# The up stage of a fused attention and feed-forward kernel: seven-product sums made by ScalarE copies and TensorE, and four plain tiles ahead of them

## The chip, the cores and the metric
One Trainium2 chip, one core. The metric is device time of one execution in microseconds (us), median of three. Engines are named as in the profile: PE (TensorE), DVE (VectorE), ACT (ScalarE), POOL (GpSimd), SP (its queue issues the DMAs).

## The reference
Attention with hashed buckets over q, k, v of (2, 8, 768, 64), then two feed-forward blocks on x of 1536 tokens by 512. The first is the one that matters here:

```python
def _moe_ref(x, w_gate, w_val, w_out):      # w_gate, w_val: 512 x 1536; w_out: 1536 x 512
    g = x @ w_gate
    silu = g * (1.0 / (1.0 + np.exp(-g)))
    val = x @ w_val
    return (silu * val @ w_out).astype(np.float32)
```

The second is x @ w_in (512 x 2048), a leaky relu with alpha, and a product with w_out (2048 x 512).

## The kernel before
After the attention the kernel runs each of two batches b (768 tokens) through an up stage (gate, val and silu(gate) * val), a down stage, and eight blocks of the second feed-forward. Activations lie transposed, features on partitions and tokens on columns, in two halves of 384 (HALF). Every fp32 value is held as hi (rounded to fp32r by ACT or POOL) and lo (the rest, by DVE or POOL), and each product is three matmuls: hi*hi, lo*hi, hi*lo (lines 1786, 1787 and 1788, in the helper product). Each engine runs its own list in the order written; semaphores hold the lists together.

The up stage makes 12 tiles (F1) of 128 features. Tiles 0 and 1 are "plain" (up on PE, L1849): 48 matmuls each, two gate and two val halves, into banks 4f to 4f+3 of PSUM's eight. Their weights come by DMA into w_raw, ACT rounds them (cut_w_hi, L923), POOL makes the low half (cut_w, L794). ACT then applies the sigmoid (L964), DVE multiplies gate and sigmoid (first_gate, L1349) and by val (first_values, L1357; semaphore sf_ok). ACT rounds the result into s_hi (L969) and POOL makes s_lo (L752).

Tiles 2 to 11 are five pairs. A pair, for w=0 (gate) and w=1 (val), is a product of a 256 x 256-by-pieces weight block and the 2 x 2 quarters of x, made with seven products p1 to p7 (42 matmuls instead of 48 per w). The x side needs sums t1 to t4 of quarters (x_sums on DVE, L1365 to 1378: eight instructions of 128x768; rounded by ACT, L976; low halves ut_lo by POOL, L787). The weight side needs sums s1 to s4 (up_sums on POOL, L773 to 780, into one buffer, sums), rounded by ACT (L990, L991 pieces, L997 sums) with low halves by DVE (L1389, L1391 pieces, L1397 sums). The results are c11 = p1+p2 and, by way of u2 = p1+p6 and u3 = u2+p7, c21 = u3+p4, c22 = u3+p5 and c12 = u2+p5+p3. TensorE adds p2 onto p1, p7 onto p6 and p3 onto p5 in the banks; ACT keeps p1 and p5 in SBUF (up_keep, L1007; tile up_kept); DVE makes u2, u3, c21, c22 and c12 with five additions per w (up_sum, L1427). PE's order in a w is UP_ORDER. p2 waits until ACT has kept p1. Gates are L1020 (ACT sigmoid) and L1433 (DVE), results L1446.

SP issues the weight loads in the order of the tiles; each waits until the buffer's last reader is done. The down stage (PE, first row psum<-s_hi,w_hi) needs six s tiles at first and all twelve after two of its chunks.

## Time and profile before

| what | value |
|---|---|
| median of three runs | 850.77 us (850.51 to 851.02) |
| the profiled execution | 851.22 us |
| its span, first to last instruction | 849.14 us |
| its mean granted TensorE clock | 0.977 |
| up stage of the first batch | 263.59 to 376.38 us |
| up stage of the second batch | 555.41 to 666.55 us |

Times in the views are microseconds from the span's start. In a timeline row the figures are start, duration, engine, line, operation, output and inputs, count, and in brackets the idle time ahead and what ended it. Consecutive matmuls overlap in their rows: the distance between starts is the rate, the duration is not.

### The profile page before, as it was taken

How to read it: one execution, taken by the hardware profiler on the slowest of the kernel's cores; microseconds unless marked ns; L12 is line 12 of the kernel's file. 1: busy time of each engine (PE TensorE's matmuls, PEld its weight loads, DVE VectorE, ACT ScalarE, POOL GpSimd, SP SyncE). 2: the span in 40 equal slices, each digit the busy share in tenths (PEclk: the TensorE clock that was granted, in tenths of full speed). 3: DMA queues.
4: the chain of work that ended last, by engine and by line, in shares of the span. 5: the costliest groups of instructions: out<-in, count | busy, mean ns of one | idle time of the engine just before them, and what ended most of it. 6: DMA issues, size and time to landing. Idle time of an engine off the chain costs nothing. (4 is left out here: it accounts for less than half of the span.)

```text
span 849.1 us, 12642 instructions
## 1 busy us (share of the span) xinstructions
PE 796.7 (94%) x4460; PEld 740.6 (87%) x4460; DVE 669.8 (79%) x1128; ACT 438.2 (52%) x848; POOL 368.2 (43%) x328
## 2 busy tenths in 40 slices
PE   6999999999999588989999999997988999999998
PEld 5899999999889588889988888897888899888896
DVE  5999999999996799880399788587998416988864
ACT  3888888888793454542343332234554335342241
POOL 3343343344126755544534432265665545352420
PEclk8999999999999699999999999997999999999999
DMA  7864564563301112211313123041212123113102
GB/s 173 199 140 106 130 148 92 114 147 76 69 1 50 50 50 59 61 56 56 93 51 99 50 80 95 1 146 30 73 51 62 53 85 99 51 50 100 50 26 74
DMA packets 98750, 67.87 MB, mean 80 GB/s; under 512 B 31640, under 2 KB 86936, under 8 KB 98688
## 3 DMA queue, kind: packets, MB, share of 16 engines
q1 hardware_dynamic: 97056, 66.67, 30.0%
q8 instruction: 36, 0.59, 0.3%
q10 hardware_dynamic: 1568, 0.39, 0.2%
q14 instruction: 26, 0.21, 0.1%
q0 software_dynamic: 64, 0.00, 0.0%
HBM read 45.10 MB, written 3.15 MB: 57 GB/s over the span
## 5 line engine op out<-in xcount | busy, mean ns | idle before, releaser
L1201 DVE TENSOR_TENSOR pt_lo<-psum,pt_hi 128x384 fp32r<-128x384 f32 x192 | 97.2, 547 | 10.7 <-ACT pt_hi L872 9.6
L872 ACT ACTIVATE pt_hi<-psum 128x384 fp32r<-128x384 f32 x192 | 83.7, 488 | 33.6 <-PE psum L1682 30.9
L898 ACT ACTIVATE prob<-psum,rbias 128x768 f32<-128x768 f32 x96 | 95.8, 998 | 6.8 <-DVE rbias L1216 6.8
L1208 DVE TENSOR_REDUCE negmax<-psum 128x1 f32<-128x768 f32 x96 | 90.9, 947 | 0.0
L1682 PE MATMUL psum<-ident,prob 128*128 128x128 f32 x576 | 82.1, 279 | 8.1 <-ACT prob L898 7.9
L1682 PEld LDWEIGHTS psum<-ident,prob 128*128 128x128 f32 x576 | 63.2, 140 | 22.8 <-ACT prob L898 18.5
L1786 PE MATMUL psum<-w_hi,g_hi 128*128 128x512 f32 x192 | 76.0, 396 | 0.1
L1787 PE MATMUL psum<-w_lo,g_hi 128*128 128x512 f32 x192 | 75.9, 396 | 0.0
L1788 PE MATMUL psum<-w_hi,g_lo 128*128 128x512 f32 x192 | 75.9, 395 | 0.0
L805 POOL TENSOR_TENSOR w_lo<-w_out_raw,w_hi 128x512 fp32r<-128x512 f32 x32 | 43.0, 1365 | 69.1 <-ACT w_hi L1086 69.1
L794 POOL TENSOR_TENSOR w_lo<-w_raw,w_hi 128x1024 fp32r<-128x1024 f32 x18 | 43.5, 2418 | 67.7 <-ACT w_hi L923 67.7
L1764 PE MATMUL psum<-pt_hi,vs 128*128 128x384 f32 x192 | 66.6, 347 | 0.5 <-DVE o_sum L1247 0.3
L1786 PE MATMUL psum<-x_hi,in_hi 128*128 128x384 f32 x144 | 51.1, 355 | 15.1 <-DVE sf L1357 9.6
L1764 PE MATMUL psum<-pt_lo,vs 128*128 128x384 f32 x192 | 64.7, 337 | 0.0
L1788 PE MATMUL psum<-s_hi,w_lo 128*128 128x384 f32 x192 | 64.5, 336 | 0.0
L1787 PE MATMUL psum<-s_lo,w_hi 128*128 128x384 f32 x192 | 64.5, 336 | 0.0
L1786 PE MATMUL psum<-s_hi,w_hi 128*128 128x384 f32 x192 | 64.5, 336 | 0.0
L752 POOL TENSOR_TENSOR s_lo<-sf,s_hi 128x768 fp32r<-128x768 f32 x24 | 48.3, 2031 | 25.9 <-ACT s_hi L969 25.9
L1740 PE MATMUL psum<-ka,qa 128*128 128x384 f32 x192 | 56.8, 377 | 0.2 <-DVE kb L1307 0.2
L1788 PE MATMUL psum<-x_hi,in_lo 128*128 128x384 f32 x144 | 49.9, 347 | 0.0
L1787 PE MATMUL psum<-x_lo,in_hi 128*128 128x384 f32 x144 | 49.8, 346 | 0.0
L1743 PE MATMUL psum<-kb,qb 76*128 76x384 f32 x192 | 49.2, 337 | 0.0
(213 smaller groups left out, 2292.5 us busy)
## 6 DMA issues: line engine op xcount, KB each, us to landing
w_out_raw<-moe_w_out SPq DMA_DIRECT2D x32, 256.0 KB, 3.0
w_raw<-moe_w_in SPq DMA_DIRECT2D x32, 256.0 KB, 3.7
w_raw<-moe_w_gate SPq DMA_DIRECT2D x24, 256.0 KB, 3.3
w_raw<-moe_w_val SPq DMA_DIRECT2D x24, 256.0 KB, 3.3
w_raw<-moe_w_out SPq DMA_DIRECT2D x32, 192.0 KB, 2.7
ka<-tk_hi SPq DMA_DIRECT2D x30, 192.0 KB
raw_k<-k SPq DMA_DIRECT2D x16, 192.0 KB, 3.2
raw_v<-v SPq DMA_DIRECT2D x8, 384.0 KB, 3.4
```

The costliest lines, as they stand in the source:

```text
L752: nc.gpsimd.tensor_tensor(s_lo[:, f, :].rearrange("p (h n) -> p h n", h=2), sf[:, row], s_hi[:, f, :].rearrange("p (h n) -> p h n", h=2).b ...
L872: nc.scalar.activation(pt_hi[:, at // GROUP % 2, 3 * hf:3 * hf + 3, t_cols(t)], u.rearrange("p (k n) -> p k n", k=3), ACT.Copy).then_inc(h ...
L898: nc.scalar.activation(prob[:, g % 2, :].rearrange("p (h n) -> p h n", h=2), psum[:, s0:s0 + 2, 0:HALF], ACT.Exp, bias=rbias[:, u, 0:1], s ...
L1201: nc.vector.tensor_tensor(pt_lo[part], u.rearrange("p (k n) -> p k n", k=3), pt_hi[part].bitcast(fp32), ALU.subtract).then_inc(lo_ok, 1)
L1208: nc.vector.tensor_reduce(negmax[:, u, 0:1], psum[:, s0:s0 + 2, 0:HALF], AX.XY, ALU.max, negate=True).then_inc(max_ok, 1)
L1682: ins = nc.tensor.transpose(u[:, n * P:n * P + P], tile, ident[:, :])
L1740: nc.tensor.matmul(psum[:, s0 + hf, 0:HALF], qa[:, slot, t_cols(t)], ka[:, slot, half(hf)], start=True, stop=False)
L1743: ins = nc.tensor.matmul(psum[:, s0 + hf, 0:HALF], qb[0:76, slot, t_cols(t)], kb[0:76, slot, half(hf)], start=False, stop=True)
L1764: ins = nc.tensor.matmul(psum[:, OUT_BANK, 0:HALF], vs[:, hd // 2 % 2, hd % 2, kt, :], part[:, n % 2, kt, :], start=kt == 0 and part is pt_hi,
L1786: nc.tensor.matmul(dst, ah, bh, start=first and n == 0, stop=False, skip_group_check=onto)
L1787: nc.tensor.matmul(dst, ah, bl, start=False, stop=False, skip_group_check=onto)
L1788: ins = nc.tensor.matmul(dst, al, bh, start=False, stop=last and n == len(pairs) - 1, skip_group_check=onto)
```

## The change
Four plain tiles instead of two (UP_PLAIN), the third and fourth in the banks and buffers of the first two; four pairs instead of five. The first pair's gate pieces get a place of their own (gate_hi, gate_lo), t1 gets one too, and the weight sums of val use w2_out_raw, so there are two buffers of sums. PE's order is now p1, p5, p6, p2, p7, p3, p4. ACT copies p1 into the bank where p6 is then added (giving u2), u2 into the bank where p3 is added, u3 into the bank where p4 is added (giving c21), and p5 into SBUF (up_copy). DVE adds p5 twice: c22 = u3 + p5 and c12 = u2 + p3 + p5. In the lists of ACT, DVE and POOL the work at the start of the stage is in another order.

```diff
-UP_PAIRS = F1 // 2
-UP_ORDER = ["p1", "p6", "p2", "p4", "p5", "p7", "p3"]
-UP_SUMS = ["u2", "u3", "c21", "c22", "c12"]
-UP_TILES = ["c11", "c21", "c22", "c12"]
-UP_BANKS = {"p1": 0, "p2": 0, "c11": 0, "p5": 1, "p3": 1, "c12": 1, "p6": 2, "p7": 2, "c22": 2, "p4": 3, "c21": 3}
-S_TILES = 2 + 4 * (UP_PAIRS - 1)
-UP_SPLIT = 2 * (UP_PAIRS - 1)
+UT_ORDER = ["t2", "t3", "t4", "t1"]
+UP_PAIRS, FIRST_PAIR = F1 // 2, UP_PLAIN // 2
+UP_ORDER = ["p1", "p5", "p6", "p2", "p7", "p3", "p4"]
+UP_COPIES = ["p1", "p5", "u2", "u3"]
+UP_SUMS = ["c22", "c12"]
+UP_TILES = ["c11", "c22", "c12", "c21"]
+UP_BANKS = {"p1": 0, "p2": 0, "c11": 0, "p3": 1, "c12": 1, "p6": 2, "p7": 2, "c22": 2, "p5": 3, "p4": 3, "c21": 3}
+S_TILES = UP_PLAIN + 4 * (UP_PAIRS - FIRST_PAIR)
+UP_SPLIT = 2 * (UP_PAIRS - FIRST_PAIR)
...
+        def bank_read(b, i, w, name):
+            if i == FIRST_PAIR:
+                return sf_ok, S_TILES * b + UP_PLAIN - 1 + w
+            if w == 0:
+                return usg_ok, gate_count(b, i - 1, name)
+            return sf_ok, s_count(b, i - 1, name)
...
             for b in range(B):
-                for i in range(1, UP_PAIRS):
+                for f in range(2, UP_PLAIN):
+                    up(b, f, f % 2)
+                for i in range(FIRST_PAIR, UP_PAIRS):
                     up_split(b, i, 0)
                     up_split(b, i, 1)
                 for m in range(KB // 2):
...
             for b in range(B):
-                up_sums(b, 1, 0)
-                for n, src in enumerate((xs[2], xs[0], xs[3])):
+                cut_w(w_count(b, 2), 0)
+                s_lo_row(b, 0, F1 * b + 1, 0)
+                cut_w(w_count(b, 3), 1)
+                up_sums(b, FIRST_PAIR, 0)
+                s_lo_row(b, 1, F1 * b + 2, 1)
+                for n, src in enumerate((xs[2], xs[0], xs[3], xs[1])):
                     x_sum_low(b, n, src)
-                s_lo_row(b, 0, F1 * b + 1, 0)
-                up_sums(b, 1, 1)
-                s_lo_row(b, 1, F1 * b + 2, 1)
-                for i in range(1, UP_PAIRS):
-                    if i > 1:
-                        if b > 0 and i == 5:
-                            pool.wait_ge(stored, 16 * NT * b)
-                        s_lo_pair(b, i - 1)
+                s_lo_row(b, 2, F1 * b + 3, 0)
+                up_sums(b, FIRST_PAIR, 1)
+                s_lo_row(b, 3, F1 * b + 4, 1)
+                for i in range(FIRST_PAIR, UP_PAIRS):
+                    if b > 0 and i == 5:
+                        pool.wait_ge(stored, 16 * NT * b)
                     for w in range(2):
...
+            def up_copy(b, i, w, name):
+                act.wait_ge(uprod_ok, uprod_count(b, i, w, {"u2": "p6", "u3": "p7"}.get(name, name)))
+                if name == "p5":
+                    if b > 0 or i > FIRST_PAIR:
+                        act.wait_ge(ucomb_ok, ucomb_count(b, i, w, "c12") - 4)
+                    dst = up_kept[:, w, :]
+                elif name == "u3":
+                    act.wait_ge(ukeep_ok, copy_count(b, i, w, "p5"))
+                    dst = up_bank(w, "p4")
+                else:
+                    act.wait_ge(*bank_read(b, i, w, "c22" if name == "p1" else "c12"))
+                    dst = up_bank(w, "p6" if name == "p1" else "p3")
+                src = {"u2": "p6", "u3": "p7"}.get(name, name)
+                nc.scalar.activation(dst, up_bank(w, src), ACT.Copy).then_inc(ukeep_ok, 1)
...
             for b in range(B):
-                up_quarters(b, 1, 0)
+                def plain_hi(f):
+                    cut_w_hi(0, CHUNKS * b + f, up_ok, 2 * UP_PLAIN * b + 2 * (f - 1))
                 first_sigmoid(b, 0)
-                up_round_sums(b, 1, 0)
+                plain_hi(2)
+                s_high(0, 0, S_TILES * b + 1)
+                first_sigmoid(b, 1)
+                plain_hi(3)
+                up_quarters(b, FIRST_PAIR, 0)
+                s_high(1, 1, S_TILES * b + 2)
+                up_round_sums(b, FIRST_PAIR, 0)
                 round_xs(b, 0, xs[2], 7)
                 round_xs(b, 1, xs[0], 6)
                 round_xs(b, 2, xs[3], 8)
-                s_high(0, 0, S_TILES * b + 1)
-                first_sigmoid(b, 1)
-                round_t1(b)
-                s_high(1, 1, S_TILES * b + 2)
-                for i in range(1, UP_PAIRS):
-                    up_quarters(b, i, 1)
-                    up_keep(b, i, 0, "p1")
-                    up_round_sums(b, i, 1)
-                    if i > 1:
+                round_xs(b, 3, xs[1], 5)
+                first_sigmoid(b, 2)
+                s_high(2, 0, S_TILES * b + 3)
+                first_sigmoid(b, 3)
+                up_quarters(b, FIRST_PAIR, 1)
+                up_round_sums(b, FIRST_PAIR, 1)
+                for i in range(FIRST_PAIR, UP_PAIRS):
+                    if i == FIRST_PAIR:
+                        up_copy(b, i, 0, "p1")
+                        s_high(3, 1, S_TILES * b + 4)
+                        up_copy(b, i, 0, "p5")
+                        up_copy(b, i, 0, "u2")
+                    else:
+                        s_high_row(b, i - 1, 0)
+                        up_copy(b, i, 0, "p1")
+                        up_round_sums(b, i, 1)
+                        up_copy(b, i, 0, "p5")
+                        up_copy(b, i, 0, "u2")
+                        up_quarters(b, i, 1)
                         s_high_row(b, i - 1, 1)
-                    sigmoid(b, i, "c11")
-                    if i > 1:
-                        s_high_row(b, i - 1, 0)
-                    up_keep(b, i, 0, "p5")
-                    sigmoid(b, i, "c21")
-                    sigmoid(b, i, "c22")
-                    up_keep(b, i, 1, "p1")
-                    sigmoid(b, i, "c12")
+                    up_copy(b, i, 0, "u3")
+                    for name in UP_TILES:
+                        sigmoid(b, i, name)
+                    up_copy(b, i, 1, "p1")
                     if i + 1 < UP_PAIRS:
                         up_quarters(b, i + 1, 0)
+                    else:
+                        cut_w_hi(0, CHUNKS * b + UP_CHUNKS, uprod_ok, 7 * up_at(b, i, 1))
+                    up_copy(b, i, 1, "p5")
+                    up_copy(b, i, 1, "u2")
+                    if i + 1 < UP_PAIRS:
                         up_round_sums(b, i + 1, 0)
-                    else:
-                        cut_w_hi(0, CHUNKS * b + UP_CHUNKS, up_ok, 4 * b + 2)
-                    up_keep(b, i, 1, "p5")
-                cut_w_hi(0, CHUNKS * b + UP_CHUNKS + 1, up_ok, 4 * b + 4)
-                for row in (1, 0):
+                    up_copy(b, i, 1, "u3")
+                cut_w_hi(0, CHUNKS * b + UP_CHUNKS + 1, uprod_ok, 7 * up_at(b, UP_PAIRS - 1, 1))
+                for row in range(2):
                     s_high_row(b, UP_PAIRS - 1, row)
                 for n in range(DOWN_CHUNKS - 2):
                     cut_w_hi(0, CHUNKS * b + UP_CHUNKS + 2 + n, down_ok, 2 * KB * b + n + 1)
...
             def up_sum(b, i, w, name):
-                p1, p5, u2 = (up_kept[:, w, n, :] for n in range(3))
...
+                if name == "c22":
+                    dve.wait_ge(ukeep_ok, copy_count(b, i, w, "u3"))
                 else:
-                    dve.wait_ge(ucomb_ok, ucomb_count(b, i, w, "u2"))
-                    dst, src, other = up_bank(w, "c12"), up_bank(w, "p3"), u2
-                nc.vector.tensor_tensor(dst, src, other, ALU.add).then_inc(ucomb_ok, 1)
+                    dve.wait_ge(uprod_ok, uprod_count(b, i, w, "p3"))
+                    dve.wait_ge(ukeep_ok, copy_count(b, i, w, "p5"))
+                tile = up_bank(w, name)
+                nc.vector.tensor_tensor(tile, tile, up_kept[:, w, :], ALU.add).then_inc(ucomb_ok, 1)
...
             for b in range(B):
-                x_sums(b)
-                up_quarters_low(b, 1, 0)
-                up_sums_low(b, 1, 0)
                 first_gate(b, 0)
                 first_values(b, 0)
+                x_sums(b)
                 first_gate(b, 1)
-                t1_low(b)
                 first_values(b, 1)
-                for i in range(1, UP_PAIRS):
-                    if i > 1:
-                        last_results(b, i - 1)
-                    up_sum(b, i, 0, "u2")
-                    up_quarters_low(b, i, 1)
-                    up_sums_low(b, i, 1)
-                    gate(b, i, "c11")
-                    up_sum(b, i, 0, "u3")
-                    up_sum(b, i, 0, "c21")
+                up_quarters_low(b, FIRST_PAIR, 0)
+                up_sums_low(b, FIRST_PAIR, 0)
+                first_gate(b, 2)
+                first_values(b, 2)
+                first_gate(b, 3)
+                up_quarters_low(b, FIRST_PAIR, 1)
+                up_sums_low(b, FIRST_PAIR, 1)
+                first_values(b, 3)
+                for i in range(FIRST_PAIR, UP_PAIRS):
+                    if i > FIRST_PAIR:
+                        result(b, i - 1, "c21")
+                        up_sums_low(b, i, 1)
+                        up_quarters_low(b, i, 1)
                     up_sum(b, i, 0, "c22")
-                    gate(b, i, "c21")
                     up_sum(b, i, 0, "c12")
-                    gate(b, i, "c22")
-                    gate(b, i, "c12")
-                    up_sum(b, i, 1, "u2")
+                    for name in UP_TILES:
+                        gate(b, i, name)
                     if i + 1 < UP_PAIRS:
                         up_quarters_low(b, i + 1, 0)
+                    result(b, i, "c11")
+                    if i + 1 < UP_PAIRS:
                         up_sums_low(b, i + 1, 0)
-                    result(b, i, "c11")
-                last_results(b, UP_PAIRS - 1)
+                    up_sum(b, i, 1, "c22")
+                    result(b, i, "c22")
+                    up_sum(b, i, 1, "c12")
+                    result(b, i, "c12")
+                result(b, UP_PAIRS - 1, "c21")
...
                 pe.wait_ge(wlo_ok, w_count(b, f))
+                if f > 1:
+                    pe.wait_ge(sf_ok, S_TILES * b + f - 1)
+                s = f % 2
                 for w in range(2):
                     for hf in range(2):
                         if b + f + w + hf == 0:
...
                 a, x = FACTORS[name]
                 pe.wait_ge(uqlo_ok if a[0] == "a" else uslo_ok, up_at(b, i, w) + 1)
-                if i == 1 and w == 0 and x[0] == "t":
...
+                if i == FIRST_PAIR and w == 0 and name == "p5":
+                    pe.wait_ge(utlo_ok, 4 * (b + 1))
+                if name == "p1":
+                    pe.wait_ge(*bank_read(b, i, w, "c11"))
+                elif name == "p5":
+                    pe.wait_ge(*bank_read(b, i, w, "c21"))
+                else:
+                    pe.wait_ge(ukeep_ok, copy_count(b, i, w, {"p6": "p1", "p2": "p1", "p7": "u2", "p3": "u2", "p4": "u3"}[name]))
                 at = piece(a).start
-                onto = name in ("p2", "p3", "p7")
+                onto = name not in ("p1", "p5")
...
                     pe.wait_ge(xlo_ok, X_DONE)
-                up(b, 1)
-                for i in range(1, UP_PAIRS):
+                for f in range(1, UP_PLAIN):
+                    up(b, f)
+                for i in range(FIRST_PAIR, UP_PAIRS):
                     for w in range(2):
                         for name in UP_ORDER:
                             up_product(b, i, w, name)
-                pe.wait_ge(usg_ok, gate_count(b, UP_PAIRS - 1, "c12"))
```

## Rows read from the trace of the kernel before

**Rows 1.** The page, span and busy time (share of the span).

```profile
span 849.1 us, 12642 instructions
...
PE 796.7 (94%) x4460; PEld 740.6 (87%) x4460; DVE 669.8 (79%) x1128; ACT 438.2 (52%) x848; POOL 368.2 (43%) x328
```

**Rows 2.** Timeline, PE: first and last of the up stage's stretches.

```profile
263.59 0.42 PE L1786 MATMUL psum<-x_hi,w_hi 128*128 128x384 f32 x1
...
278.07 0.34 PE L1788 MATMUL psum<-x_hi,w_lo 128*128 128x384 f32 x1
...
376.38 0.34 PE L1786 MATMUL psum<-s_hi,w_hi 128*128 128x384 f32 x1
...
555.41 0.33 PE L1786 MATMUL psum<-x_hi,w_hi 128*128 128x384 f32 x1
...
666.55 0.34 PE L1786 MATMUL psum<-s_hi,w_hi 128*128 128x384 f32 x1
```

**Rows 3.** Waits of PE, 255 to 390 us, then 540 to 690: total, times, longest.

```profile
PE psum L1786 <- ACT up_kept L1007: 9.3, 5, 2.4
PE psum L1786 <- DVE sf L1357: 6.7, 1, 6.7
PE psum L1786 <- DVE val_lo L1397: 1.7, 4, 0.5
...
PE psum L1786 <- DVE sf L1357: 2.9, 1, 2.9
```

**Rows 4.** Stretches: length, busy PE, PEld, DVE, ACT, POOL, PEclk, DMA share, GB/s.

```profile
285.10:294.60 9.50, 7.11 (x21) 6.66 (x22) 5.84 (x7) 5.67 (x9) 7.11 (x6) 0.51 0.00 1
...
335.40:338.90 3.50, 3.50 (x13) 3.50 (x13) 3.40 (x7) 1.94 (x4) 0.05 (x1) 0.51 0.01 2
```

**Rows 5.** Timeline, DVE: additions of x_sums, low halves of weight pieces and sums.

```profile
268.26 5.72 DVE L1365 TENSOR_TENSOR xs<-x_hi,x_lo 128x768 f32<-128x768 f32 x4 [2.84 <-POOL x_lo L657]
273.90 0.95 DVE L1369 TENSOR_TENSOR xs<-xs 128x768 f32<-128x768 f32 x1
...
302.32 0.42 DVE L1391 TENSOR_TENSOR w_lo<-w_raw,w_hi 128x256 fp32r<-128x256 f32 x1
...
309.59 2.07 DVE L1391 TENSOR_TENSOR val_lo<-w_raw,val_hi 128x256 fp32r<-128x256 f32 x1
311.58 2.86 DVE L1397 TENSOR_TENSOR val_lo<-sums,val_hi 128x1024 fp32r<-128x1024 f32 x1
```

**Rows 6.** Timeline, PE and ACT: handoffs of p1 to p2, one covered, one waited for.

```profile
306.42 0.33 PE L1788 MATMUL psum<-x_hi,w_lo 128*128 128x384 f32 x1
...
307.63 0.34 PE L1786 MATMUL psum<-x_hi,w_hi 128*128 128x384 f32 x1
...
306.85 0.49 ACT L1007 ACTIVATE up_kept<-psum 128x384 f32<-128x384 f32 x1
...
316.93 0.48 ACT L1007 ACTIVATE up_kept<-psum 128x384 f32<-128x384 f32 x1
...
317.56 0.41 PE L1786 MATMUL psum<-x_hi,val_hi 128*128 128x384 f32 x1 [1.73 <-ACT up_kept L1007]
...
334.98 0.41 PE L1786 MATMUL psum<-x_hi,val_hi 128*128 128x384 f32 x1 [1.75 <-ACT up_kept L1007]
```

**Rows 7.** POOL by line (ns min/median/max, first and last start), then its timeline.

```profile
L752 POOL TENSOR_TENSOR s_lo<-sf,s_hi x24: 1818/2020/2391, 285.9 to 672.8; 128x768 fp32r<-128x768 f32 x24
...
L794 POOL TENSOR_TENSOR w_lo<-w_raw,w_hi x18: 2392/2401/2665, 372.7 to 705.3; 128x1024 fp32r<-128x1024 f32 x18
...
295.98 0.73 POOL L774 TENSOR_TENSOR sums<-w_raw 128x256 f32<-128x256 f32 x1
...
309.10 4.26 POOL L752 TENSOR_TENSOR s_lo<-sf,s_hi 128x768 fp32r<-128x768 f32 x2 [1.95 <-ACT s_hi L969]
```

**Rows 8.** ACT by line, 263 to 376 us: busy us, mean ns, idle before.

```profile
L969 ACT ACTIVATE s_hi<-sf 128x768 fp32r<-128x768 f32 x10 | 8.4, 836 | 8.0 <-DVE sf L1357 8.0
L997 ACT ACTIVATE val_hi<-sums 128x1024 fp32r<-128x1024 f32 x5 | 5.3, 1054 | 0.0
```

More of the change, by code:

```diff
@@ L437, in up_part @@
         def up_part(b, part, k):
[L439 to L441 removed]
+            if part in UT_ORDER:
+                return tuple(x[:, k, :] for x in ut_tile(UT_ORDER.index(part)))
+            return tuple(x[:, k, :] for x in x_quarter(b, part))
         def piece(name):
@@ L1020, in sigmoid @@
                 nc.scalar.activation(of_tile(expg, name), up_bank(0, name), ACT.Sigmoid).then_inc(usig_ok, 1)
             def s_high_row(b, i, row):
-                s_high(2 * i + row, row, s_count(b, i, "c22" if row else "c12"))
+                s_high(2 * i + row, row, s_count(b, i, "c21" if row else "c12"))
             def round_x2(b, part, k, src):
@@ L1444, in result @@
                 row = int(name[1]) - 1
-                dve.wait_ge(slo_ok, s_rows(b, i - 1, row) if i > 1 else F1 * b + row + 1)
+                dve.wait_ge(slo_ok, s_rows(b, i - 1, row) if i > FIRST_PAIR else F1 * b + UP_PLAIN - 1 + row)
                 nc.vector.tensor_tensor(of_tile(sf, name), up_bank(1, name), of_tile(expg, name),
                                         ALU.mult).then_inc(sf_ok, 1)
-            def last_results(b, i):
-                for name in ("u3", "c21", "c22"):
-                    up_sum(b, i, 1, name)
-                result(b, i, "c21")
-                result(b, i, "c22")
-                up_sum(b, i, 1, "c12")
-                result(b, i, "c12")
             def x2_low(b, part, k, src):
```

155 lines of the change are left out of this document (65 added, 90 removed).

## The prediction

> **What bounds the kernel now.** I read first the busy shares of the page: TensorE (PE) is busy for 94% of the span [rows 1], so only what PE waits for, the clock it gets and the number of its matmuls can move the end. The change touches only the up stage, twice per run, from the first plain product to the first product of the down stage: 263.59 to 376.38 and 555.41 to 666.55 [rows 2], 112.8 and 111.1 us. In there PE issues 504 and 516 matmuls (12 of the first batch's are made earlier, in the attention). At full clock a 384-column matmul follows the last after 0.1734 us (306.42 to 307.63 is seven steps [rows 6]), so these need 87.4 and 89.5 us. 25.4 and 21.6 us are overhead.
>
> PE's waits [rows 3] say where it is: 6.7 us (2.9 in the second batch) between the plain products and the seven-product ones, for DVE's value product; 9.3 us in five waits for ScalarE's (ACT's) kept p1, one per pair of tiles; 1.7 us for the low half of the val sums. The second batch repeats the last two with 9.3 and 1.5. The view by stretches adds the clock [rows 4]: after the join PE is granted 0.51 of full speed, its 1.2 GHz level, for 9.5 us (the second batch repeats it), and once more per batch for 3.5 us. In there a matmul takes 0.32 us instead of 0.1734: some 31 matmuls per batch lose 0.147 us each, 4.6 us.
>
> **PE's own work.** Two more plain tiles cost 2 x 48 = 96 matmuls, the dropped pair saves 14 x 6 = 84. So PE has 12 more per batch, 516 and 528: +2.1 us each, +4.2 in all.
>
> **The pairs.** Now a pair takes 17.42 us (317.56 to 334.98 [rows 6]) for 84 x 0.1734 = 14.57 us of products: the p1 wait of w=1 sits behind two sigmoids and these behind DVE's val_lo, where an instruction of 0.42 us takes 2.07 and the next 2.86 [rows 5] while POOL runs two s_lo from 309.10 [rows 7]. The change takes 6 of 10 combining additions per pair from DVE (each steps about 0.5 us, so 3 us) and gives ACT 4 copies more of 0.49 us (8 instead of 4). ACT then has 8 copies, 4 sigmoids, two roundings of pieces and of sums [rows 8] and two s_hi: about 11.5 us in 14.6, so it is not the bound by its sum. Each of p6, p7 and p4 now waits for a copy of the product two places before. The nearest row: p1's last matmul starts at 306.42, ACT's copy at 306.85, and p2, behind one other product, starts at 307.63 without a gap. When ACT is free a copy can start at once; when PE waits it starts 0.63 us after the copy's start (316.93 to 317.56) [rows 6]. So 1.21 us stand against some 1.0 to 1.15: a handoff costs nothing, with less than 0.1 us to spare, if ACT is free. There are 3 x 2 x 4 x 2 = 48.
> The destination of three copies in four is a PSUM bank, which no ACT row shows. I take 0.49 us [rows 6], that of PSUM to SBUF; DVE's additions into PSUM and into SBUF are alike, so from below nothing, from above 0.3 us each.
> The Trainium skill (ScalarE: Activation LUTs, Step-by-step: what each stage is for) says that ScalarE writes PSUM faster than SBUF; by that the handoffs would have a little more room, and the sum would be the same.
>
> One handoff per pair is late by the order: at a pair's start ACT first does s_hi of row 0, which waits for the chain copy of u3, DVE's c22, its result, c12, its result. From the start of p7 (w=1): copy at +1.24, c22 at +1.8, the three others 0.65, 0.5 and 0.65 later, s_hi at +4.2, copy of p1 at +4.95, p6 at +5.58 where PE could be at +5.20. With refill 0.46 us; DVE's low half of the sums may just then wait for one of POOL's sums (0.7 us [rows 7]), so I take 0.8 for each of 3 boundaries, and 0.2 inside a pair where p1's copy of w=1 meets the last sigmoid: 3.0 us per batch, bounds 1.4 and 5. The idle pieces are too short for the clock: even 1.7 us dropped it in only 2 of 8 such places.
>
> **The join, first batch.** Here the change adds work that is not covered. The rule I use is read from [rows 5]: while POOL runs one instruction that reads SBUF, a DVE instruction with two SBUF inputs waits for its end, and the other way round. The four additions of before that met POOL's four sums took 5.72 us, not 4 x 0.95. Durations: DVE 0.95 per full addition [rows 5]; POOL 1.82 at least (s_lo, and ut_lo of the same size), 2.40 (a weight tile), 0.73 (a sum) [rows 7]; ACT 1.05 and 0.84 [rows 8].
> Until tile 1's result: tile 0's products end at 270.0 and DVE has its result at 272.4. The eight additions of x_sums now stand behind it (before they began at 268.3). The first waits for POOL's low half of tile 2 (271.4 to 273.8), the second for s_lo of tile 0 (to 276.6), the sixth for the low half of tile 3, whose rounding had to wait for tile 1's products (280.3 to 282.7), the last two for one sum each: x_sums ends at 286.95, the gate and value of tile 1 at 288.9. PE ends tile 2 at 278.25 + 48 x 0.1734 = 286.6 and waits for that bank until 289.0: 2.4 us.
> Until the first seven-product handoff: ACT is in order and stuck on s_hi of tile 1. Then come s_hi (289.75), s_lo (291.65), DVE's low sums (292.8), four ut_lo (300.1; p5 starts then), a piece of DVE, s_lo of tile 2 (302.5), another piece, four sums (305.8), ACT's rounding of them (306.85), and only behind it in ACT's queue the copy of p1; p6 at 307.4. PE had tile 3 until 297.3, p1 and p5 until 301.3. So 192 products' worth (33.3 us) starting at 263.6 end in 307.4, not 296.9: 10.5 us of idle time, where the old join had 6.7 + 2.4.
> **Second batch**: tile 0's value waits for 555.41 + 48 x 0.1734, so x_sums starts at 565, not at 556.2 as before; DVE had done it in time that was free. The same chain gives tile 1's result at 582.3 and p6 at 600.9; 204 matmuls would have ended at 590.8: 10.1 us idle, where it was 2.9 + 2.4.
> Of this rule the Trainium skill says the same (SBUF — State Buffer, Who interferes with whom): a VectorE instruction with two SBUF inputs and a GpSimd one that reads SBUF exclude each other. Without it x_sums would end 7 us sooner and the sum would be some 5 us per batch better; the trace here agrees with it (0.42 against 2.07).
> **Clock**: 6 us idle before p6 bring the half level, as 6.7 and 2.9 did. In the old join a second wait of 2.4 us fell into the slow part; here none does. I take 4 us at half: 16 matmuls x 0.147 = 2.4 us per batch (bounds 1.6 and 4.6).
>
> **Sum.** First batch: p6 at 307.4; 54 products of six, 56.2 us; 2.4 clock; 3.0 pairs: down starts at 369.0, not 376.4, 7.4 less. Second, 600.9 and the same 61.6: 662.5, not 666.55: 4.1 less. The order of the rest of PE's work is unchanged (down waits for s_lo and for cut weights that POOL has 3 us and more in hand), so 11.5 us come off the profiled execution's 851.22 us: 839.7. That execution is 0.45 above the median of 850.77, so I predict 839.3.
>
> **Rivals.**
> *A, the join is shorter.* DVE and POOL collide less, or ACT's wait is shorter: with x_sums out sooner, up to 5 us per batch. For: the times are a chain of 20 steps; against: each collision has its like in [rows 5]. About 833.
> *B, the clock stays down.* The wait before p6 is followed by small ones (p7, the first boundary) and the slow part lasts 9.5 us as before: (9.5 - 4)/0.32 x 0.147 = 2.5 us per batch, 844.4.
> *C, slower.* The 48 handoffs: if a copy into PSUM, or its release, takes 0.3 us more than I took, PE waits 0.3 to 0.4 at each: 48 x 0.32 = 15 us, 855. It decides from 0.24 us above the room (11.5/48). For: the room is under 0.1 us and no row shows ACT writing PSUM; against: DVE shows no such price.
> *D, no change.* The boundary takes the place of the old wait: DVE's chain before the result of c12 is held by POOL's s_lo (1.8 us) at each of six boundaries, 6 x 1.8 = 10.8 us: 850.
>
> **Chances.** Forecast (836 to 843) 0.60, A 0.14, B 0.14, C 0.08, D 0.04. 834 to 846 holds the forecast, B and half of A. Less than 0.2% (1.7 us) can't be told from no change: faster 0.88, same 0.04, slower 0.08.
>
> **What would show it.** The page after: 24 matmuls more, some 50 us less of DVE's busy time (68 additions of 0.55 us and four sets of low halves fewer, four plain results more), some 7 more of ACT's (24 copies more, eight sigmoids and four sets of roundings fewer, four plain sigmoids and weight roundings more). PE's waits: some 2.4 us for DVE sf and 6 us for the copy at the join, twice; inside the pairs only waits of about 0.5 to 1 us at a pair's first copy. The period of a pair near 15.5, not 17.4. Down's first product near 369 and 662.5. I am wrong if p6 of most pairs shows a gap (C), if the join's wait is under 3 us (A), or if a granted clock of 0.5 appears for more than 5 us after it (B).

## The result, and the profile after

The changed kernel takes 832.38 us (median of 4 runs, 831.79 to 833.22) against 850.89 us of the kernel before on the same chip: ratio 0.9782 (95% interval 0.9765 to 0.9799), 18.5 us faster. The prediction, 839.3 us with a range of 834 to 846, had the direction, and was 6.9 us too high; the time lies 1.6 us below its range. The profiled execution took 832.04 us.

The page of the changed kernel, span and busy times, to be set beside [rows 1]:

```profile
span 830.2 us, 12551 instructions
...
PE 792.1 (95%) x4484; PEld 739.5 (89%) x4484; DVE 610.1 (73%) x1038; ACT 443.6 (53%) x860; POOL 373.7 (45%) x318
```

PE has the 24 matmuls more; DVE has 59.7 us less (some 50 forecast), ACT 5.4 more (some 7 forecast). The timeline of PE, first product of each up stage and of the down stage behind it, answers to [rows 2]:

```profile
261.96 0.42 PE L1827 MATMUL psum<-x_hi,w_hi 128*128 128x384 f32 x1
...
364.34 0.34 PE L1827 MATMUL psum<-s_hi,w_hi 128*128 128x384 f32 x1
...
544.76 0.33 PE L1827 MATMUL psum<-x_hi,w_hi 128*128 128x384 f32 x1
...
648.42 0.34 PE L1827 MATMUL psum<-s_hi,w_hi 128*128 128x384 f32 x1
```

| stretch | before | after | difference | forecast |
|---|---|---|---|---|
| to the first up stage | 263.59 | 261.96 | -1.6 | 0 |
| up stage, first batch | 112.79 | 102.38 | -10.4 | -7.4 |
| down stage to the second up stage | 179.03 | 180.42 | +1.4 | 0 |
| up stage, second batch | 111.14 | 103.66 | -7.5 | -4.1 |
| the rest | 182.6 | 181.8 | -0.8 | 0 |

The gain is in the up stages, and so is the error: of the 7.7 us by which the profiled execution missed its forecast of 839.7, 3.0 and 3.4 are there (the unchanged stretches add 1.0; there before had a piece at half clock near 10 us, and after one near 454). PE's waits in the first up stage (total, times, longest), against [rows 3]:

```profile
PE psum L1827 <- ACT psum L1055: 7.0, 4, 5.5
PE psum L1827 <- issue: 1.4, 1, 1.4
```

The waits for DVE's sf (6.7) and for its low halves (1.7) are gone, and 9.3 us of waits for kept copies became one of 5.5 at the join and three of 0.2 to 0.6 at the pairs' starts. The 1.4 us "issue" stands ahead of p5, whose last low half POOL has just made. The timeline of PE at p5 and p6 of the first pair, then at the starts of two pairs, with ACT's copy ahead of the first of them:

```profile
296.16 0.41 PE L1827 MATMUL psum<-ut_hi,gate_hi 128*128 128x384 f32 x1 [1.35 <-issue]
...
302.93 0.66 PE L1827 MATMUL psum<-ut_hi,gate_hi 128*128 128x384 f32 x1 [5.48 <-ACT psum L1055]
...
335.58 0.48 ACT L1055 ACTIVATE psum<-psum 128x384 f32<-128x384 f32 x1
...
336.20 0.41 PE L1827 MATMUL psum<-ut_hi,w_hi 128*128 128x384 f32 x1 [0.63 <-ACT psum L1055]
...
351.71 0.41 PE L1827 MATMUL psum<-ut_hi,w_hi 128*128 128x384 f32 x1 [0.64 <-ACT psum L1055]
```

A pair takes 15.51 us (336.20 to 351.71), not 17.42 [rows 6], and nothing inside it waits: the handoffs through ACT (a copy that TensorE needs before it adds the next product) are covered. The clock behind p6 (stretch, as [rows 4]) is at the half level for 18 matmuls:

```profile
303.00:308.80 5.80, 5.80 (x18) 5.80 (x19) 1.53 (x2) 1.60 (x3) 3.32 (x4) 0.50 0.26 80
```

And the join, where the forecast missed: the timeline of ACT, of DVE, then of POOL, first batch.

```profile
264.37 1.28 ACT L1004 ACT_TABLE_LOAD   x1 [2.30 <-PE psum L1829]
266.63 0.81 ACT L1004 ACTIVATE expg<-psum 128x768 f32<-128x768 f32 x1 [0.97 <-POOL x_lo L689]
...
269.44 7.40 DVE L1434 TENSOR_TENSOR xs<-x_hi,x_lo 128x768 f32<-128x768 f32 x4
276.77 0.95 DVE L1438 TENSOR_TENSOR xs<-xs 128x768 f32<-128x768 f32 x1
277.75 0.96 DVE L1441 TENSOR_TENSOR xs<-xs 128x768 f32<-128x768 f32 x1
278.74 3.03 DVE L1444 TENSOR_TENSOR xs<-xs 128x768 f32<-128x768 f32 x1
281.80 1.38 DVE L1447 TENSOR_TENSOR xs<-xs 128x768 f32<-128x768 f32 x1
...
284.08 0.96 DVE L1426 TENSOR_TENSOR sf<-psum,expg 128x768 f32<-128x768 f32 x1
...
269.62 3.01 POOL L826 TENSOR_TENSOR w_lo<-w_raw,w_hi 128x1024 fp32r<-128x1024 f32 x1 [3.03 <-ACT w_hi L959]
272.59 2.57 POOL L784 TENSOR_TENSOR s_lo<-sf,s_hi 128x768 fp32r<-128x768 f32 x1
277.95 3.01 POOL L826 TENSOR_TENSOR w_lo<-w_raw,w_hi 128x1024 fp32r<-128x1024 f32 x1 [2.79 <-ACT w_hi L959]
```

Measured from the start of the stage, tile 1's value product (284.08 + 0.96) is done at 23.1 us, where the forecast had 25.3 (288.9 less 263.59). Its three causes are read here. The table load ran while PE was still at tile 0's gate product, not behind the wait, so the first addition starts at 7.5 us, not 8.8. It starts 0.18 us ahead of POOL's cut of tile 2 and gets through, where the forecast had it wait for the cut. And the sixth addition passes before POOL's cut of tile 3 holds the seventh, so that one POOL sum is met after it, not two. The cut itself ends at 19.0 us of the stage (277.95 + 3.01), as forecast (19.1). PE therefore ends tile 2 only 0.3 us before the bank is free (no row of its own in the waits above), where 2.4 us of waiting were forecast.

From there to p6 the forecast had 18.5 us and the trace 17.9 in both batches (18.6 forecast in the second). The last links, POOL, ACT and the copy (timeline):

```profile
296.03 2.27 POOL L784 TENSOR_TENSOR s_lo<-sf,s_hi 128x768 fp32r<-128x768 f32 x1
...
300.59 0.72 POOL L812 TENSOR_TENSOR w_out_raw<-w_raw,w_out_raw 128x256 f32<-128x256 f32 x1
...
301.35 1.06 ACT L1035 ACTIVATE val_hi<-w_out_raw 128x1024 fp32r<-128x1024 f32 x1 [6.46 <-POOL w_out_raw L812]
302.31 0.47 ACT L1055 ACTIVATE psum<-psum 128x384 f32<-128x384 f32 x1
```

### The profile page after: what moved, and what is told of

It reads as the page before. It is cut to its first block, busy times and chain, and to the rows that moved or that the text cites. A ratio compares the mean times of both kernels' runs of the same rounds, so it can differ in the third digit from the quotient of the medians.

```text
span 830.2 us, 12551 instructions
## 1 busy us (share of the span) xinstructions
PE 792.1 (95%) x4484; PEld 739.5 (89%) x4484; DVE 610.1 (73%) x1038; ACT 443.6 (53%) x860; POOL 373.7 (45%) x318
## 4 chain that ended last, share of the span: by engine, by line
PE 75%; DVE 10%; ACT 7%; POOL 4%; issue 2%; DMA 1%; DVEq 0%; ACTq 0%; POOLq 0%
PE psum L1827 18%; PE psum L1828 17%; PE psum L1829 17%; PE psum L1723 9%; PE psum L1805 6%; ACT prob L934 3%; PE psum L1784 3%; PE psum L1781 3%; ACT pt_hi L908 2%; POOL ut_lo L819 2%; DVE xs L1434 2%; POOL s_lo L784 1%; DVE in_lo L1549 1%; DVE t_lo L1499 1%; DVE xs L1444 1%
## 5 line engine op out<-in xcount | busy, mean ns | idle before, releaser
L934 ACT ACTIVATE prob<-psum,rbias 128x768 f32<-128x768 f32 x96 | 95.8, 998 | 5.2 <-DVE rbias L1280 5.2
L826 POOL TENSOR_TENSOR w_lo<-w_raw,w_hi 128x1024 fp32r<-128x1024 f32 x22 | 55.3, 2514 | 85.7 <-ACT w_hi L959 85.7
L1723 PEld LDWEIGHTS psum<-ident,prob 128*128 128x128 f32 x576 | 63.2, 140 | 22.9 <-ACT prob L934 18.5
L837 POOL TENSOR_TENSOR w_lo<-w_out_raw,w_hi 128x512 fp32r<-128x512 f32 x32 | 43.3, 1374 | 69.9 <-ACT w_hi L1132 69.9
L784 POOL TENSOR_TENSOR s_lo<-sf,s_hi 128x768 fp32r<-128x768 f32 x24 | 46.5, 1942 | 34.7 <-ACT s_hi L1009 34.7
L959 ACT ACTIVATE w_hi<-w_raw 128x1024 fp32r<-128x1024 f32 x22 | 23.3, 1059 | 61.5 <-PE psum L1829 61.4
L1827 PE MATMUL psum<-x_hi,w_hi 128*128 128x384 f32 x164 | 55.1, 336 | 0.2
L1828 PE MATMUL psum<-x_lo,w_hi 128*128 128x384 f32 x164 | 55.0, 335 | 0.0
L1829 PE MATMUL psum<-x_hi,w_lo 128*128 128x384 f32 x164 | 54.9, 335 | 0.0
```

Source lines behind the costliest of these rows:

```text
L784: nc.gpsimd.tensor_tensor(s_lo[:, f, :].rearrange("p (h n) -> p h n", h=2), sf[:, row], s_hi[:, f, :].rearrange("p (h n) -> p h n", h=2).b ...
L826: ins = nc.gpsimd.tensor_tensor(w_lo[:, slot, at:at + n], w_raw[:, slot, at:at + n], w_hi[:, slot, at:at + n].bitcast(fp32), ALU.subtract)
L934: nc.scalar.activation(prob[:, g % 2, :].rearrange("p (h n) -> p h n", h=2), psum[:, s0:s0 + 2, 0:HALF], ACT.Exp, bias=rbias[:, u, 0:1], s ...
L1723: ins = nc.tensor.transpose(u[:, n * P:n * P + P], tile, ident[:, :])
L1827: nc.tensor.matmul(dst, ah, bh, start=first and n == 0, stop=False, skip_group_check=onto)
L1828: nc.tensor.matmul(dst, ah, bl, start=False, stop=False, skip_group_check=onto)
```

## The experiments

Ten kernels, each beside runs of the kernel before on its own chip. "At" times are counted from the start of the up stage; batch 1 and 2 are the two batches. The times in the last three columns are those of one profiled execution per kernel; in pad3 it was the fastest of four by 2.1 us (838.24).

| kernel | us (lowest to highest) | ratio to before, interval | tile 1's value at | p6 at, batch 1, 2 | up stage, batch 1, 2 |
|---|---|---|---|---|---|
| forecast | 839.3 | | 25.3 | 43.8, 45.5 | 105.4, 107.1 |
| changed | 832.38 (831.79 to 833.22) | 0.9782 (0.9765, 0.9799) | 23.1 | 41.0, 43.0 | 102.4, 103.7 |
| x_late | 832.99 (832.56 to 834.15) | 0.9792 (0.9777, 0.9807) | 23.9 | 41.8, 43.8 | 102.3, 104.4 |
| late_load | 833.76 (833.35 to 834.42) | 0.9807 (0.9788, 0.9826) | 24.2 | 42.1, 43.0 | 102.7, 104.4 |
| x_lag | 838.48 (837.75 to 839.98) | 0.9868 (0.9843, 0.9892) | 25.8 | 43.7, 45.7 | 105.2, 106.3 |
| pad | 836.65 (836.44 to 837.35) | 0.9834 (0.9819, 0.9849) | | 41.2, 43.2 | 103.3, 107.0 |
| pad3 | 840.44 (838.24 to 840.56) | 0.9879 (0.9857, 0.99) | | 41.3, 43.3 | 104.6, 107.3 |
| plain2 | 841.47 (838.04 to 841.73) | 0.9888 (0.9861, 0.9914) | | | 106.9, 109.0 |
| act_first | 825.47 (823.18 to 825.89) | 0.9696 (0.9677, 0.9714) | | | 98.6, 100.6 |
| order_both | 820.76 (820.09 to 822.69) | 0.965 (0.9628, 0.9671) | | | 95.8, 97.5 |
| x_first | 829.32 (828.42 to 831.21) | 0.9747 (0.973, 0.9764) | | 41.0, 40.8 | 101.2, 101.4 |
| order_x | 816.59 (815.1 to 817.26) | 0.9597 (0.9581, 0.9614) | | | 95.4, 95.3 |

**x_late: the order of the first collision.**

```diff
+                dve.wait_ge(wlo_ok, w_count(b, 2))
                 x_sums(b)
```

> The changed kernel, with one wait more: DVE starts the eight additions of x_sums only when POOL has made the low half of plain tile 2, which is the order of the collisions that the prediction had assumed. Theory (the step that failed is the place of x_sums among POOL's instructions: DVE was about 1.3 us ahead of the forecast, its first addition came before POOL's instruction, and the collisions fell elsewhere): the value product of tile 1 ends 2.0 to 2.6 us later than in the changed kernel (285.0 in the first batch), PE waits 2 us or more ahead of tile 3, the first p6 comes 2 to 2.9 us later in each batch, and the time is 4 to 6 us longer, about 837. Rival (what was forecast wrong lies behind p6, in the pairs or the clock, and the join would absorb a later start): within 1.5 us of the changed kernel.

It took 0.6 us more than the changed kernel, which the intervals of the two ratios do not tell from nothing. The timeline of DVE and of POOL in it:

```profile
272.79 5.18 DVE L1434 TENSOR_TENSOR xs<-x_hi,x_lo 128x768 f32<-128x768 f32 x4 [2.53 <-POOL w_lo L826]
...
270.37 2.39 POOL L826 TENSOR_TENSOR w_lo<-w_raw,w_hi 128x1024 fp32r<-128x1024 f32 x1 [3.03 <-ACT w_hi L959]
```

DVE waits 2.5 us, but its four additions then take 5.18 us, not 7.40, and POOL's cut 2.39, not 3.01: most of the wait replaces a collision. The value product and p6 come 0.8 us later, in both batches. The theory of 4 to 6 us fell, and the time lies within the rival's 1.5 us, though not for its reason, as p6 did move. By the positions in the trace, the order of that collision is worth 0.8 us of the 2.8 and 2.5 by which p6 came sooner than forecast. The Trainium skill (SBUF — State Buffer, Who interferes with whom) has VectorE with two SBUF inputs and GpSimd exclude each other; these two rows agree, and the same additions beside a running cut cost 2.2 us more.

**late_load: the table load behind the wait.**

```diff
+        spare = sb("spare", [P, P])
...
                 s = f % 2
+                if f == 0:
+                    nc.scalar.activation(spare[:, :], ident[:, :], ACT.Copy)
                 nc.scalar.activation(expg[:, s], psum...
```

> Edit: ScalarE makes one 128x128 copy of a constant into a spare tile behind the wait of tile 0's sigmoid and ahead of the sigmoid, in both batches, so that the table load (1.28 us), which ran while the gate product of tile 0 was still under way, comes behind that wait, as the forecast had it. Theory (the forecast's join was too long by slack at its head): tile 0's sigmoid starts some 1.4 us later in the first batch, VectorE's first addition then falls behind the start of GpSimd's cut, tile 1's value product ends 1.4 to 2.2 us later after the stage's start (24.4 to 25.3 in place of 23.08), p6 moves by as much less the 0.3 us, and the whole run gets 1 to 2.5 us longer; the second batch has no table load there and moves by 0.2 us. Rival (the head of the join has slack of its own, and only the later chain of sums counts): under 0.5 us, with p6 where it was.

The timeline of ACT, then of DVE, with the additions that meet POOL's cut of tile 3 (the sixth) and its sums (the last two):

```profile
268.60 0.31 ACT L1006 ACTIVATE spare<-ident 128x128 f32<-128x128 f32 x1 [4.57 <-POOL x_lo L690]
268.92 1.28 ACT L1007 ACT_TABLE_LOAD   x1
270.21 0.81 ACT L1007 ACTIVATE expg<-psum 128x768 f32<-128x768 f32 x1
...
273.02 6.50 DVE L1437 TENSOR_TENSOR xs<-x_hi,x_lo 128x768 f32<-128x768 f32 x4
...
280.43 3.03 DVE L1444 TENSOR_TENSOR xs<-xs 128x768 f32<-128x768 f32 x1
283.49 1.38 DVE L1447 TENSOR_TENSOR xs<-xs 128x768 f32<-128x768 f32 x1
284.90 1.38 DVE L1450 TENSOR_TENSOR xs<-xs 128x768 f32<-128x768 f32 x1
```

The load comes behind the wait, and the additions start 1.6 us later in the stage. But they now start behind POOL's cut and take 6.50 us, so tile 1's value product is only 1.1 us later (24.2), and p6 1.1 (42.1, second batch unmoved): the theory's mechanism, a little under its 1.4 to 2.2. The intervals of the two ratios overlap, so the 1.4 us of the median is no proof by itself; the positions in the trace are. This run has the forecast's order all through: the first addition behind the cut of tile 2, and three left behind the cut of tile 3. Yet its value product comes 1.1 us before the forecast's 25.3. The sixth addition ends at 19.5 us of the stage where the forecast had 20.1 (282.7 + 0.95, less 263.59), and the last two take 1.38 us each beside POOL's sums, where the forecast added a whole sum and a whole addition (some 1.65). The forecast's own row had 5.72 us for four such additions, 1.43 each [rows 5].

**x_lag: the join as long as forecast.**

```diff
                 n = 8 * b
+                hi, lo = x_quarter(b, "b12")
+                for tile in (xs[2], xs[3]):
+                    nc.vector.tensor_tensor(tile[:, :, :], hi.bitcast(fp32), lo.bitcast(fp32), ALU.add).then_inc(lag_ok, 1)
...
+                    if part == "b22":
+                        dve.wait_ge(lag_ok, 2 * b + 2)
```

> Edit: VectorE makes two more additions of the same 128x768 size (results not used) ahead of the x sums in each batch. Theory (the join is one chain through VectorE: x sums, tile 1's value product, the roundings, the low halves, p6): the two take 1.9 to 2.9 us, tile 1's value product ends by that much later, the wait before tile 3 grows from 0.27 to 2 to 3 us, the wait before p6 stays near 5.5 us, the first p6 and the down stage come 1.9 to 2.9 us later in each batch, and the run takes 836 to 838.5 us. That would also give back the forecast's 839.3 us almost, from the join alone. Rival (after the x sums there is slack, at ScalarE's roundings or GpSimd's low halves): less than half of that, under 834.5 us, and a p6 wait that shrinks as tile 3's grows.

The timeline of PE at tile 3 and at p6, then the stretch behind the first of them (as [rows 4]):

```profile
289.58 0.66 PE L1833 MATMUL psum<-x_hi,w_hi 128*128 128x384 f32 x1 [2.81 <-DVE sf L1427]
...
307.32 0.66 PE L1833 MATMUL psum<-ut_hi,gate_hi 128*128 128x384 f32 x1 [5.49 <-ACT psum L1056]
```

```profile
289.50:293.00 3.50, 3.42 (x12) 3.45 (x13) 2.58 (x3) 3.50 (x5) 2.61 (x2) 0.55 0.37 110
```

Two additions put tile 1's value product, p6 and the down stage later by 2.7, 2.7 and 2.8 us (2.7, 2.7 and 2.6 in the second batch), and p6's wait stays 5.5: the chain has no slack. With tile 1's value at 25.8, near the forecast's 25.3, the rest comes near the forecast: 2.8 us ahead of tile 3 (forecast 2.4), p6 at 43.7 and 45.7 (43.8 and 45.5), stages of 105.2 and 106.3 (105.4 and 107.1), 838.5 us (839.3). Part of that closeness is luck: the value product is 0.5 us late and the chain behind it 0.6 us shorter than forecast, and PE waits 8.3 us (2.8 + 5.5), not 10.5, but has a piece at half clock behind tile 3's wait that the forecast did not have. So most of the error at p6, 2.2 us of 2.8 (1.8 of 2.5 in the second batch), sits ahead of tile 1's value product, and 0.6 to 0.7 behind it.

**pad and pad3: the room at a handoff.**

```diff
+                if name != "p5":
+                    nc.scalar.activation(spare[:, :], ident[:, :], ACT.Copy)
                 nc.scalar.activation(dst, up_bank(w, src), ACT.Copy).then_inc(ukeep_ok, 1)
```

> The changed kernel with one small ScalarE instruction more (128x128, SBUF to SBUF, nothing uses it) right ahead of each copy of p1, u2 and u3, behind the wait for the product. From the steps of ScalarE's rows by width (0.39 for 384 columns, 0.75 for 768) it delays the copy by 0.15 to 0.2 us. Theory (a handoff has less than 0.1 us to spare): PE waits about 0.1 us more at each of 48 handoffs, and 0.26 with the refill of its pipeline: 5 to 12 us longer, 837 to 844, with a gap at p6, p7 and p4 of every pair. Rival (the room is larger, as a copy into PSUM is released sooner than one into SBUF): under 2 us longer, with gaps only at the pairs' first copies.

> Edit: ScalarE makes two 128x64 copies of a constant into a spare tile ahead of each copy of p1, u2 and u3 (six per pair), in place of the one 128x128 copy of the run named pad, which moved the ScalarE copies by 0.20 us and TensorE's step at each handoff by 0.07 (0.24 in place of 0.17). If the room at a handoff is the 0.13 us that those two numbers give, each 0.1 us more on ScalarE is 0.1 us more per handoff: with some 0.34 us of padding the step goes to 0.38, the period of a pair from 16.25 to about 17.0 us, and the run from 836.65 to 841 to 847 us. Rival (TensorE is bound within a pair by its matmuls and the 0.07 us was only the wait's own cost): the steps stay at 0.24 and the run stays under 839 us.

The timeline of pad, PE and ACT at one handoff; then that of pad3, ACT and PE:

```profile
340.11 0.39 PE L1830 MATMUL psum<-ut_hi,w_hi 128*128 128x384 f32 x1
340.34 0.33 PE L1831 MATMUL psum<-ut_lo,w_hi 128*128 128x384 f32 x1
...
339.26 0.31 ACT L1057 ACTIVATE spare<-ident 128x128 f32<-128x128 f32 x1
339.47 0.47 ACT L1058 ACTIVATE psum<-psum 128x384 f32<-128x384 f32 x1
...
342.26 0.41 PE L1830 MATMUL psum<-ut_hi,w_hi 128*128 128x384 f32 x1
```

```profile
339.62 0.41 ACT L1058 ACTIVATE spare<-ident 128x64 f32<-128x64 f32 x2
339.93 0.47 ACT L1059 ACTIVATE psum<-psum 128x384 f32<-128x384 f32 x1
...
340.54 0.41 PE L1831 MATMUL psum<-ut_hi,w_hi 128*128 128x384 f32 x1
...
342.80 0.41 PE L1831 MATMUL psum<-ut_hi,w_hi 128*128 128x384 f32 x1
```

From one product that needs a copy to the next are two products, 12 matmuls; in the changed kernel they take 2.09 us (338.38 to 340.47). The copy comes 0.21 us later in pad (339.26 to 339.47) and 0.31 in pad3, and the step takes 2.15 and 2.26: 0.06 and 0.17 more. So the room is some 0.14 us, a little more than the forecast's "less than 0.1", and beyond it ACT's delay goes to PE one for one. Both runs came out just below their ranges (4.3 us over the changed kernel where 4.6 to 11.6 were expected, 8.1 where 8.6 to 14.6): the padding was 0.21 and 0.31 us, and 48 steps of 0.06 us make 2.9, of 0.17 us 8.2. In pad the waits at the pairs' starts grew too, from 1.5 us per batch to 2.0 and 2.4.

**plain2: the copies without the two more plain tiles.**

```diff
-UP_PLAIN = 4
+UP_PLAIN = 2
```

(and ACT's, DVE's and POOL's orders of the join cut to two tiles)

> Edit: the changed kernel with two plain tiles in front in place of four, so five pairs by the new copies and products in each batch, 12 matmuls (2.1 us) fewer per batch. It keeps the copies into banks and VectorE's two sums, and takes away the part of the change that puts more plain work over the join. Theory (the pairs' shorter period, 15.5 in place of 17.42 us, carries most of the gain, and the two more plain tiles are worth little, since p6 still waits): up stage of the first batch 102 to 105.5 us, run 832 to 838 us. Rival 1 (the plain tiles hide the join and carry the gain): 840 to 850 us, with waits over 12 us ahead of the first pair. Rival 2 (the plain tiles only cost their 12 matmuls): 826 to 831 us.

PE's waits in its first up stage (total, times, longest):

```profile
PE psum L1813 <- issue: 4.4, 1, 4.4
PE psum L1813 <- DVE gate_lo L1444: 4.3, 1, 4.3
PE psum L1813 <- ACT psum L1051: 4.2, 5, 2.3
```

841.5 us, outside the theory's range and in that of rival 1, though the waits are a little under its 12 us. The pairs have the period of the changed kernel (15.51), but the join has 11 us of waits (4.35, 4.40 and 2.30) where the changed one has 7.1, and much of the first pair runs at the half level (the granted clock of the run is 0.975, not 0.988). So with the plain tiles added last the two parts share the gain evenly: the copies, with the new orders and buffers that plain2 keeps, some 9 us, and the two more plain tiles some 9, though they add 12 matmuls per batch. The plain tiles with the old pairs were not run, so what they are worth without the copies is open.

**act_first and order_both: the wait ahead of p6.** In act_first ACT makes the first pair's four copies of w=0 (gate) ahead of the rounding of the sums of w=1 (val), and tile 3's s_hi behind both. Order_both moves that rounding too, but keeps s_hi behind the first copy, has the copy of p1 of w=1 ahead of the sigmoid of c22, and DVE makes tile 3's value product ahead of the low halves:

```diff
-                up_round_sums(b, FIRST_PAIR, 1)
...
                         up_copy(b, i, 0, "u2")
+                        up_copy(b, i, 0, "u3")
+                        up_round_sums(b, i, 1)
...
+                        if i == FIRST_PAIR and name == "c22":
+                            up_copy(b, i, 1, "p1")
                         sigmoid(b, i, name)
...
+                first_values(b, 3)
                 up_quarters_low(b, FIRST_PAIR, 1)
                 up_sums_low(b, FIRST_PAIR, 1)
-                first_values(b, 3)
```

> The changed kernel with one thing moved in ScalarE's list at the first pair: the copies of p1, p5, u2 and u3 (w=0) stand ahead of the rounding of the val sums instead of behind it. Theory (the 5.5 us wait ahead of the first p6 is the place of that copy in ScalarE's queue, behind POOL's sums, and brings the slow clock after it): p6 follows p5 with no wait at about 297, but w=1 then waits some 2 us for the value product of tile 3 and for late copies; 3 to 4 us less waiting per batch, and 0 to 2.5 us less slow clock per batch: 6 to 12 us faster than the changed kernel, 820 to 826. Rival (PE is held by the low halves that POOL and DVE make, not by ScalarE's order, so that the wait only moves to w=1 whole): within 2 us of the changed kernel.

> As the kernel with ScalarE's copies ahead of the rounding, and besides, at the first pair only: DVE makes the value product of tile 3 ahead of the low halves of the val pieces, ScalarE rounds it ahead of p5's copy, and the copy of p1 of w=1 stands ahead of three of the four sigmoids. Theory: all waits of the first pair but the one for t1's low half (1.35 us) and at most 1 us more are gone, and the clock stays at full speed through the stage: 5.5 us of waiting less 1, and 2.7 us of slow clock, per batch: 12 to 15 us faster than the changed kernel, 817 to 821. Rival (POOL's chain of low halves bounds the pair anyway, with val's sums low at about 303.6): 4 us or less faster than the kernel with ScalarE's copies moved alone.

Act_first came as expected. Order_both lies within its 817 to 821, but is 11.6 us below the changed kernel where 12 to 15 were expected. The timeline of act_first, PE, its longest wait:

```profile
305.39 0.42 PE L1829 MATMUL psum<-x_hi,val_hi 128*128 128x384 f32 x1 [2.09 <-DVE sf L1428]
```

p6's wait is gone and 2.1 us are left for tile 3's value product; order_both takes these too. Where the waits go, the half clock behind them goes: no up stage of the two has a piece at the half level, and the granted clock of order_both is 0.998. So p6 waited because its copy stood in ACT's queue behind work for w=1, which PE needs later.

**x_first and order_x: the x sums first in the second batch.**

```diff
+                if b > 0:
+                    x_sums(b)
                 first_gate(b, 0)
                 first_values(b, 0)
-                x_sums(b)
+                if b == 0:
+                    x_sums(b)
```

> Edit: the changed kernel, with VectorE's eight x sums of the second batch ahead of the gate and value products of tile 0 (the first batch unchanged). Theory (the join is VectorE's chain through the x sums): in the second batch x is there long before the stage, so the x sums end some 10 to 12 us sooner after the stage's start, the low halves are there in time, the 1.4 us ahead of p5 and the 5.5 us ahead of p6 go, and so does the half clock behind them (2.4 us); against that TensorE waits some 2 to 3 us ahead of tile 2 for tile 0's value product. Second batch's up stage 97 to 99.5 us in place of 103.66, run 826 to 829.5 us. Rival (p6 of the second batch waits for something else than the x sums, as ScalarE's rounding of the piece sums behind the copies): stage over 101.5 us, run over 830.5 us.

> Edit: the run named order_both (ScalarE makes the first pair's copies ahead of the second tile's roundings, VectorE makes tile 3's value product ahead of the low halves) and the x sums first in the second batch together. Theory: in order_both p6's wait is gone already and only 1.4 us ahead of p5 and 0.6 us ahead of the second tile's first product are left for the x sums to win in the second batch, against 2 to 3 us ahead of tile 2: 820 to 822.5 us, no better than 820.76. Rival (tile 2's wait is covered, as tile 0's value product comes in time): 818.5 to 819.5 us.

The timeline of x_first, second batch, ACT and PE; then PE's waits in order_x, second up stage:

```profile
583.17 1.06 ACT L1035 ACTIVATE val_hi<-w_out_raw 128x1024 fp32r<-128x1024 f32 x1 [6.19 <-POOL w_out_raw L812]
584.14 0.47 ACT L1055 ACTIVATE psum<-psum 128x384 f32<-128x384 f32 x1
...
584.75 0.66 PE L1830 MATMUL psum<-ut_hi,gate_hi 128*128 128x384 f32 x1 [5.24 <-ACT psum L1055]
```

```profile
PE psum L1835 <- ACT psum L1055: 1.8, 3, 0.6
PE psum L1835 <- DVE val_lo L1465: 0.4, 1, 0.4
```

x_first's run, 829.3 us, is just inside the theory's 826 to 829.5, but its second stage, 101.4, fell between the two cases: it lost 2.3 us, not 4 to 7. The waits ahead of tile 3 and p5 are gone, but p6 still waits 5.2 us: POOL makes the low halves and the val sums one after the other, and ACT's rounding of the sums stands ahead of the copy. Without that rounding in front (order_x) the waits of the second up stage come to 2.2 us and its length to 95.3, from 97.5 in order_both. Order_x takes 816.6 us, 4.2 below order_both (the intervals of their ratios, 0.9581 to 0.9614 and 0.9628 to 0.9671, do not meet). In the two profiled executions, 6.0 us apart, 2.2 are that stage and 2.7 lie ahead of the first up stage (261.86 against 264.58), which the edit does not touch; over all these traces that stage starts at 261.9 to 264.6, so only the 2.2 are shown to be the edit's. The 820 to 822.5 was wrong, as the wait ahead of tile 2 came in neither kernel; that was the rival's condition, but its 818.5 to 819.5 was missed too. Order_x is the fastest kernel of this study, 4.0% under before and 1.9% under the changed one (816.59 against 832.38).

## Why the prediction was right or wrong

**The pairs: right in mechanism and period.** Period 15.51 us (near 15.5 forecast), the waits only at the pairs' first copies, 1.5 us in three (0.2, 0.63, 0.64) where 0.8 each were taken. p6 to the down stage took 61.4 and 60.7 us (forecast 61.6). The copy into PSUM took 0.47 us (0.49 taken). Of the cited rule that ScalarE writes PSUM faster (the Trainium skill, ScalarE: Activation LUTs, Step-by-step: what each stage is for) the trace shows nothing at this size: ACT's copies into PSUM take 0.47 us, and that of p5 into SBUF 0.47 too.

**PE's own work: right,** 24 matmuls more; 516 and 528 at 0.1734 us stand.

**The clock: right in kind.** 5.8 us at the half level behind p6, 18 matmuls x 0.147 = 2.6 us (2.4 taken); 4.7 us (587.7 to 592.4) in the second batch. Rival B's 9.5 us did not come, though the 5.8 us of the first batch pass the 5 that the forecast named as its sign. The forecast's count of 31 matmuls at the half level in the kernel before is low: the two stretches of [rows 4] show 21 and 13; its sum does not use that count. What the half level costs moves by itself by about a microsecond per batch: late_load's second batch has p6 where the changed kernel has it (43.0) and ends 0.7 us later.

**The join: wrong in size, and this is the step that failed.** The terms "waits for that bank until 289.0: 2.4 us" and "10.5 us of idle time" were 0.3 and some 7.1 us (0.3 + 1.35 + 5.48) in the first batch; p6 came 2.8 and 2.5 us sooner. In the first batch, 1.1 of the 2.8 are the head of the x sums: late_load puts back both the late start and the forecast's order of the first collision, and p6 comes at 42.1 in place of 41.0 (x_late puts back the order alone, for 0.8; the two do not add up). Another 1.1 is what late_load's value product is still early by: the sixth addition ends some 0.5 us sooner than forecast, and two additions beside POOL's sums cost 1.38 us each, not 1.65, against the forecast's own row. The last 0.6 is a sum of tenths in the chain to p6. In the second batch the x sums started where forecast (9.5 us) and took 13.75 us, not 15.35. There x_late gives back 0.8 and leaves the value product 1.0 us early, and the chain to p6 is 0.7 shorter. How the rest of the 1.0 divides, beyond the two additions of 1.38, no run isolates. x_lag shows the other side: make the value product as late as forecast, and the stage and the run come near the forecast's.

**The sum.** The profiled execution missed 839.7 by 7.7 us: 6.4 in the two up stages (2.8 and 2.5 ahead of p6, 0.2 and 0.9 behind it), 1.0 in stretches that the change does not touch, 0.2 around the span; the median missed 839.3 by 6.9. Rival A, "the join is shorter, about 833", is what happened, with 0.14, and for the reason that it gave (DVE and POOL collide less); it deserved more, and the range a lower end below 834. Its own sign, a join's wait under 3 us, did not show: the wait was 7.1. The forecast took a collision for certain, and at its full price, at every near coincidence of two chains estimated to some tenths.

**C and D: did not come.** No handoff shows a wait, and the boundaries cost 0.6 us, not 1.8. But pad shows how near C was: 0.14 us of room at each of 48 places.

## What to carry to other kernels

Give a chain that passes through collisions of two engines as a range whose low end has none of the narrow ones, since a wait that is put ahead of a collision mostly replaces it. Price a collision by a row that has it: an addition beside a sum took 1.38 to 1.43 us here, not the sum's time and its own. Look in an in-order queue for work of the next tile that stands ahead of a copy the present tile waits for: moving two of these, with one move on VectorE, was worth 12 us here (832.4 to 820.8). More work on the bound engine can pay when it lies over a join: two plain tiles with 12 matmuls more per batch gained 9 us.
